# First batch's values in smaller pieces, last second weights loaded earlier, turned probabilities in another home

**Trace summary.** One profiled execution on the slowest core, in us unless ns is written; L12 is line 12 of the kernel. 1 busy time (PEld: TensorE's weight loads), 2 busy tenths in 40 slices (PEclk: granted clock), 3 DMA queues, 4 the chain that ended last, 5 costly groups with the idle time before them and its releaser, 6 DMA issues.

```text
span 887.2 us, 15896 instructions
## 1 busy us (share of the span) xinstructions
PE 863.7 (97%) x6017; PEld 811.4 (91%) x6017; DVE 578.7 (65%) x791; ACT 438.6 (49%) x1052; POOL 379.1 (43%) x373
## 2 busy tenths in 40 slices
PE   8899898999999999999999999999999999999998
PEld 6799898999899999999999999988899888998896
DVE  7653889999979998984113477676634447544444
ACT  4586644654556444545655554445533336333332
POOL 4696889845598563523732100023221315212110
PEclk9698999999999999999999999999999999999999
DMA  8946043221343111202102250100501001310012
GB/s 225 317 169 200 23 154 112 64 96 45 138 128 114 57 51 40 72 1 98 38 28 86 58 181 24 48 25 24 190 25 47 25 24 49 95 45 28 24 49 71
DMA packets 32556, 72.94 MB, mean 82 GB/s; under 512 B 3584, under 2 KB 13312, under 8 KB 32128
## 3 DMA queue, kind: packets, MB, share of 16 engines
q1 hardware_dynamic: 31536, 71.00, 25.5%
q10 hardware_dynamic: 944, 0.92, 0.3%
HBM read 62.47 MB, written 9.44 MB: 81 GB/s over the span
## 4 chain that ended last, share of the span: by engine, by line
PE 80%; POOL 8%; SPq 4%; DMA 3%; DVE 2%; issue 2%; ACT 1%; POOLq 0%; ACTq 0%; DVEq 0%
PE acc L2140 19%; PE hid L2177 19%; PE hid L2112 18%; PE acc L2194 14%; PE pa L2194 7%; POOL gl L1249 2%; POOL own L1211 2%; SPq L1062 2%; DMA wb_raw<-in_w1b_dram 2%; POOL apart L1224 1%; DVE x2l L1614 1%; POOL vd L1217 1%; PE pa L2043 1%; DMA own<-in_kc_dram 1%; SPq L1022 1%
## 5 line engine op out<-in xcount | busy, mean ns | idle before, releaser
L1249 POOL TENSOR_TENSOR gl<-relu,gh 128x288 fp32r<-128x288 f32 x128 | 134.8, 1056 | 154.9 <-PE acc L2140 109.5
L2112 PE MATMUL hid<-xh,wah 128*128 128x288 f32 x512 | 154.4, 303 | 2.1 <-POOL wal L1232 1.6
L2140 PE MATMUL acc<-gh,wbh 128*128 128x288 f32 (+1 forms) x512 | 154.1, 301 | 0.0
L2140 PE MATMUL acc<-gl,wbh 128*128 128x288 f32 (+1 forms) x512 | 151.9, 297 | 0.0
L2112 PE MATMUL hid<-xh,wal 128*128 128x288 f32 x512 | 151.8, 298 | 0.0
L2140 PE MATMUL acc<-gh,wbl 128*128 128x288 f32 (+1 forms) x512 | 151.7, 296 | 0.0
L2112 PE MATMUL hid<-xl,wah 128*128 128x288 f32 x484 | 142.9, 296 | 0.0
L1828 ACT ACTIVATE relu<-hid 128x288 f32<-128x288 f32 x128 | 52.6, 411 | 149.8 <-PE hid L2112 108.4
L2177 PE MATMUL hid<-x2h,wqh 128*128 128x384 f32 x336 | 113.2, 337 | 2.4 <-DVE odd L1650 2.4
L2177 PE MATMUL hid<-x2h,wql 128*128 128x384 f32 x336 | 113.2, 337 | 0.0
L2177 PE MATMUL hid<-x2l,wqh 128*128 128x384 f32 x336 | 112.8, 336 | 0.0
(11 more groups left out here) (199 smaller groups left out, 1781.7 us busy)
## 6 DMA issues: line engine op xcount, KB each, us to landing
w2b_raw<-in_w2b_dram SPq DMA_DIRECT2D x24, 512.0 KB, 3.5
kl<-in_kw_dram SPq DMA_DIRECT2D x6, 960.0 KB, 6.6
vl<-in_vw_dram SPq DMA_DIRECT2D x6, 960.0 KB, 5.0
x2T<-ystage SPq DMA_DIRECT2D x8, 576.0 KB, 3.0
own<-in_vc_dram SPq DMA_DIRECT2D x24, 160.0 KB, 2.3
x2raw<-x2T SPq DMA_DIRECT2D x10, 384.0 KB, 3.9
out_dram<-ostage SPq DMA_DIRECT2D x30, 128.0 KB, 2.4
own<-in_kc_dram SPq DMA_DIRECT2D x12, 288.0 KB, 3.0
```

The lines of the kernel that those rows point to most:

```text
L1249: g.tensor_tensor(out=gl[:, turn % LRING1, 0:NS], in0=relu[:, f % 2, :], in1=gh[:, turn % GRING1, 0:NS].bitcast(F32), op=ALU.subtract).the ...
L2112: one = pe.matmul(dst, w[:, f, d, :], x[:, j % XRING, d, :], start=i == 0, stop=i == 3 * KT - 1)
L2140: one = pe.matmul(acc[:, d, n], w[:, f, cols], g[:, turn % ring, n], start=(f == 0 and p == 0), stop=(f == FT - 1 and p == 2))
```

**Timings so far.**

| | before |
|---|---|
| median of 3 runs | 890.88 us |
| the profiled execution's own time | 888.98 us |
| its span | 887.2 us |
| TensorE busy | 863.7 us (97%) |
| VectorE, ScalarE, GpSimd busy | 65%, 49%, 43% |
| share of TensorE in the chain that ended last | 80% |

**Reference program.**

```python
def _attn_ref(q, k, v):                     # (4, 8, 576, 64)
    q_d, k_d, v_d = (t.reshape(B, H, 144, 4, D).mean(axis=3) for t in (q, k, v))
    out_up = np.repeat(sm_attn(q_d, k_d, v_d), 4, axis=2)
    mask = np.abs(pos[:, None] - pos[None, :]) < 4
    attn = softmax(np.where(mask, scale * q @ k.T, -1e9))
    return out_up + attn @ v
x = attn_out.transpose(0, 2, 1, 3).reshape(2304, 512)
g = s * np.maximum(x @ w_in, 0) ** 2 + b    # w_in (512, 2048)
x = g @ w_out                               # w_out (2048, 512)
h = x @ w_in2
out = (h - np.tanh(h)) @ w_out2
```

**Change tried.** The value and band loads of batch 0 bring each partition's row in pieces (1 KB for values, 2 KB for the band) from an array that is laid out piece by piece, where one row was 8 or 10 KB (8 KB for the second half of a band) in one piece. The loads of the second weights' last eight blocks wait for the summed values (`value_groups`) instead of the last use of the turned probabilities (`weigh`). `pT0`, the turned probabilities, moves from the room of `wbh` to that of `wah`'s last two blocks, and the making of these two waits for `weigh`. VectorE's low parts rank a little higher in the plan, and the plan counts 390 instead of 380 bytes per ns for the early loads.

```diff
+LATE_HIGH = 14
...
-            after = [("weigh", 0, 2 * NPAIR - 1)] if half and f0 >= 2 * WGROUP else [("dense_values", FOURS - 1)] if half and f0 >= WGROUP else []
+            after = [("value_groups", i) for i in range(2)] if half and f0 >= 2 * WGROUP else [("dense_values", FOURS - 1)] if half and f0 >= WGROUP else []
...
+        if not half and f >= LATE_HIGH:
+            after.append(("weigh", 0, 2 * NPAIR - 1))
...
-            o.add("DVE", 1.1, (-1, turn) if turn < 0 else (0, 0, 24), ("w1_low", f, half), [("w1_high", f, half), ("dense_add", NPAIR - 1)])
+            o.add("DVE", 1.1, (0, 0, 19), ("w1_low", f, half), [("w1_high", f, half), ("dense_add", NPAIR - 1)])
...
-    pT0 = behind("pT0", [P, 2, 2, NOW * 2 * TQ], *room_h)
+    pT0 = behind("pT0", [P, 2, 2, NOW * 2 * TQ], o_wah + 4 * KT * P * LATE_HIGH, o_wah + 4 * KT * P * FT)
...
-                sp.dma_start(val0[0:VROWS, half, :, :, :, :].rearrange("p k t h d -> p (k t h d)"), values0[half, :, :]
+                sp.dma_start(val0[0:VROWS, half, :, :, :, :].rearrange("p k t h d -> p (k t) (h d)"), values0[half, :, :, :].rearrange("c p n -> p c n")
                              ).then_inc(s_val0[half], 16)
...
-                    sp.dma_start((band0, band1)[u][e * HD:e * HD + BROWS, 0:EVEN[e], :, :].rearrange("p c h d -> p (c h d)"),
-                                 band[u, e, :, 0:EVEN[e] * DM]).then_inc(s_band[u], 16)
+                    sp.dma_start((band0, band1)[u][e * HD:e * HD + BROWS, 0:EVEN[e], :, :].rearrange("p c h d -> p c (h d)"),
+                                 band[u, e, 0:EVEN[e], :, :].rearrange("c p n -> p c n")).then_inc(s_band[u], 16)
...
                 if f0 >= 2 * WGROUP:
-                    r, m = bank("weigh", 0, 2 * NPAIR - 1)
-                    sp.wait_ge(s_full[r], m)
+                    sp.wait_ge(s_vsum[0], 2)
+                    sp.wait_ge(s_vsum[1], 2)
...
+                elif not half and f == LATE_HIGH:
+                    rw, mw = bank("weigh", 0, 2 * NPAIR - 1)
+                    sc.wait_ge(s_full[rw], mw)
```

More of the change, by code:

```diff
@@ L90 @@
 KEYS_POOL = (3,)
+VALUES_POOL = (0,)
 LPARTS = [(0, BLOCKS // 2), (BLOCKS // 2, 1)]
@@ L274, in run @@
                 seen = self.seen.get(step[0], 0.0) if step[0] != "load_stage" or step[1] == 0 else 0.0
-                dma_free = max(dma_free, start + 1.4) + kbytes / (380.0 if step[0] in SEEN and step[:2] != ("load_stage", 2) and step[:2] != ("load_stage", 3) else 300.0)
+                dma_free = max(dma_free, start + 1.4) + kbytes / (390.0 if step[0] in SEEN and step[:2] != ("load_stage", 2) and step[:2] != ("load_stage", 3) else 300.0)
                 end = dma_free + 0.6 + seen
@@ L333, in plan @@
         o.add("SP", 0.5, (0, 1, half), ("load_values0", half), kbytes=655)
-        o.add(*(("DVE", 1.7, (0, 0, 30)) if half else ("POOL", 4.0, (0, 3, half))), ("value_groups", half), [("load_values0", half)])
+        o.add(*(("POOL", 4.0, (0, 3, half)) if half in VALUES_POOL else ("DVE", 1.7, (0, 0, 30))), ("value_groups", half), [("load_values0", half)])
     o.add("SP", 1.0, (0, 1, 2), ("load_band0",), kbytes=885)
@@ L807, in build @@
     s_fours, s_fpair, s_fsum = [sem(f"s_fours{i}") for i in range(NPAIR)], sem("s_fpair"), sem("s_fsum")
-    s_vpair, s_vsum, s_pcv = sem("s_vpair"), [sem(f"s_vsum{i}") for i in range(2)], sem("s_pcv")
+    s_vsum, s_pcv = [sem(f"s_vsum{i}") for i in range(2)], sem("s_pcv")
     s_q1, s_val0, s_band = sem("s_q1"), [sem(f"s_val0{i}") for i in range(2)], [sem(f"s_band{i}") for i in range(2)]
@@ L925, in kept, with value_parts @@
         return slice(first_one, first_one + len(thirds_of(b, i)))
+    def value_parts(half):
+        t = val0[0:HG, half, :, :, :, :].rearrange("p k t h d -> p k t (h d)")
+        return t, vd[0:HG, :, half * NPAIR:(half + 1) * NPAIR, :].rearrange("p k h d -> p k (h d)")
     def wait_scaled(e, b, i):
@@ L1178, in gpsimd_program @@
             elif kind == "value_groups":
[L1179 to L1184, removed]
+                half, = key
+                g.wait_ge(s_val0[half], 16)
+                t, sums = value_parts(half)
+                g.tensor_tensor(out=t[:, :, 0:2, :], in0=t[:, :, 0:2, :], in1=t[:, :, 2:4, :], op=ALU.add).then_inc(s_vsum[half], 1)
+                g.wait_ge(s_vsum[half], 1)
+                g.tensor_tensor(out=sums, in0=t[:, :, 0, :], in1=t[:, :, 1, :], op=ALU.add).then_inc(s_vsum[half], 1)
             elif kind == "masks":
@@ L1330, in vector_program @@
             elif kind == "value_groups":
[L1331 to L1336, removed]
+                half, = key
+                ve.wait_ge(s_val0[half], 16)
+                t, sums = value_parts(half)
+                ve.tensor_tensor(t[:, :, 0:2, :], t[:, :, 0:2, :], t[:, :, 2:4, :], ALU.add).then_inc(s_vsum[half], 1)
+                ve.wait_ge(s_vsum[half], 1)
+                ve.tensor_tensor(sums, t[:, :, 0, :], t[:, :, 1, :], ALU.add).then_inc(s_vsum[half], 1)
             elif kind == "query_groups":
@@ L2064, in tensor_program @@
                 else:
-                    pe.wait_ge(s_vsum[hp // 2], hp // 2 + 1)
+                    pe.wait_ge(s_vsum[hp // 2], 2)
                 for kh in range(turned_in(b)):
@@ L2223 @@
     laid["fours0"] = laid["q0"].reshape(NPAIR, P, NOW * TQ, GROUP).transpose(0, 1, 3, 2).reshape(NPAIR, P, NOW_Q)
-    rows = _np.zeros((NSUB, 2, BROWS, PAIRED, HEADS, HD), v.dtype)
+    rows = _np.zeros((NSUB, 2, PAIRED, BROWS, HEADS, HD), v.dtype)
     for u in range(NSUB):
         for c in range(BLOCKS):
-            rows[u, c % 2, :BK, c // 2] = vp[0][:, u * NS + c * QB:u * NS + c * QB + BK].transpose(1, 0, 2)
-    laid["band"] = rows.reshape(NSUB, 2, BROWS, PAIRED * DM)
+            rows[u, c % 2, c // 2, :BK] = vp[0][:, u * NS + c * QB:u * NS + c * QB + BK].transpose(1, 0, 2)
+    laid["band"] = rows.reshape(NSUB, 2, PAIRED, BROWS, DM)
     tall = lambda t: _np.pad(t, [(0, 0)] * (t.ndim - 2) + [(0, VROWS - HG), (0, 0)])
-    laid["values0"] = tall(v[0].reshape(2, HEADS // 2, 2, HG, GROUP, HD).transpose(0, 3, 2, 4, 1, 5).reshape(2, HG, -1))
+    laid["values0"] = tall(v[0].reshape(2, HEADS // 2, 2, HG, GROUP, HD).transpose(0, 2, 4, 3, 1, 5).reshape(2, 2 * GROUP, HG, -1))
     fours = lambda t: t[1:].reshape(BATCH - 1, NPAIR, P, GROUPS, GROUP).transpose(0, 1, 2, 4, 3).reshape(BATCH - 1, NPAIR, P, STAGE)
```

**Estimate beforehand.** TensorE sets the end, almost without a gap after about 37 us, so time is won only in the first 110 us, with the transfer queue setting the pace up to 36 us. 890.9 - 3 - 2 = 886 us, range 880.5 to 890.5.

**After the run.** Run time went down by 1.1%.

The kernel after takes 880.37 us (median of 4 runs, 879.14 to 882.53), the kernel before, run beside it, 890.59: a ratio of 0.9887 [0.9862, 0.9913], 10.2 us less. The profiled executions differ by 8.2 us in span, 887.2 against 879.0.

The account below looks back on a forecast made before the run.

Parts of the forecast that it names:

- The term of the early loads: Between 80 and 110 us: last 2 MB of second weights come before 73 us, split in spare time; counted 2 us.
- The term of the pieces: First 36 us: value and band rows cut into 1 and 2 KB move at 330 GB/s; weight stream starts 3 us earlier.
- the smaller term: Between 80 and 110 us: the last second weights loaded earlier, counted 2 us against 3 us for the start.
- opposite case: At the start: only 48 or 72 rows to write to set the slow rate; 893 us, slower given 0.09.
- Its second step: At the start of the kernel: nothing is won by cutting the loads into pieces.
- its third: The 2 MB of weights, now queued ahead of the next batch's loads, cost 2 us.
- its first: Value and band loads: the slow rate comes from only 48 or 72 rows to write to, not piece size.
- What came back later: After 90 us: VectorE and GpSimd, near full, may give some of the gain back; no size given.
- The new home: Turned probabilities moved: delays only two splits, needed after 80 us; counted as nothing.

**Why the prediction was half right.**

**The main cause.** The time comes from the loads of the last eight blocks of second weights being issued by 46 us instead of at 73.6. Put alone into the kernel before (with the new home that they need, and one pair of VectorE's later steps held in its old order) they took it from 890.8 to 878.75 us, a gain of 12.0; with them alone taken back from the kernel after, it went from 880.4 to 896.39, where the loads left even later than before the change, at 80.98 us. Before the change the loads were issued at 73.61 us, the ninth block was rounded at 82.12, and the ninth output block started at 89.99, 11.75 us after the eighth. The plan, which has these loads wait for the last weighing (the last use of the turned probabilities), had put small attention products ahead of that block; the clock was granted at 0.66 on the mean from 80 to 90 us, and twelve products of the first layer took 2.90 us instead of 1.58. TensorE waited again, 1.57 us up to 102.20, for GpSimd's low part of a first weight, and the clock was granted at 0.83 from 100 to 110 us.

**The term of the early loads was mis-sized.** This is the step that failed in size: the prediction saw idle time and a slow clock between 80 and 110 us, but put the early loads at 2 us, because much of that "hangs on VectorE's late sums and stays". Put in alone, with the order held, they were worth 12.0 us. In the profiles of before and after nearly all of the loss in that stretch went: 2.75 of 3.2 us of idle time and all of the lower clock, 7.9 us together. What went wrong was to take the idle time and the slow clock of that stretch for losses that mostly had causes of their own. They had one cause: with nothing but the early loads and the new home put in, TensorE was busy for all of 80 to 110 us at a clock of 1.00. The trace of before had shown where to look: loads issued only at 73.61 us though the transfer engines were busy 0.23 of the time from 60 to 70 us, and then no output block between 80 and 89.99 us. The gap of 11.75 us between two output blocks, where the two before stood 4.0 us apart, points to the size of the loss; the 3.2 us of idle time do not.

**The term of the pieces was wrong in kind.** The prediction took the slow rate of the value and band loads, 160 to 231 GB/s against 340 to 414, for an effect of rows of 8 and 10 KB, and counted 3 us of earlier start, the larger of its two terms. In pieces the loads ran at 112 to 223 GB/s from 13 to 25 us, the values landed 1.4 us later, and the first layer's products began at 39.05 us instead of 36.70; with these loads alone put back into whole rows, the kernel took 879.71 us against 880.37 with pieces, no difference that the runs resolve. So the right direction came from the smaller term alone.

The prediction had named an opposite case: few rows to write to set the rate, nothing is won at the start, and the earlier weights cost 2 us in the queue. Its second step came, its third did not, and its first is not shown, as no run changed the number of rows. The trace's packet records of the kernel after bear on it: a band piece of 2 KB took 195 ns in the median from 18 to 21.5 us, and a weights piece of the same 2 KB 87 ns from 27 to 29 us, 48 rows against 128. But in the kernel before weights pieces of 2 KB took 169 ns from 21 to 23 us, while band rows of 8 and 10 KB moved beside them. What moves beside the slow loads is slow too; what limits them stays open, except that it is not the size of the piece.

The Trainium skill bears on this point: "SBUF — State Buffer", section "Door 1: The DMA port swizzle", says that a transfer's rate depends on how many of 16 memory ports its partitions reach, and that partitions 0 to 63 reach the same eight as 0 to 31. Half of the page's ceiling of 435 GB/s, 218 GB/s, is then an estimate for a load of 48 rows; the trace agrees, 184 to 234 GB/s and 220 on the mean from 33 to 39 us, while the second band loads ran. It does not cover the whole slow stretch: the values' 80 rows moved at 184 GB/s on the mean from 13 to 18 us, slower than the band's 48.

**What came back later.** The prediction said that VectorE and GpSimd, near full after 90 us, may give some of the gain back, at no stated price. Some of the lead did go, but the record shows another way: the first tile's results came 14.0 us earlier and the last only 8.1, since TensorE had put off attention work from the first tile to the second (50 products more between the results of the two). That part of the 14.0 us was never a gain. How the plan falls out was worth as much as a term of the sum: with the early loads alone the kernel took 885.65 us, with VectorE standing 7.91 us in front of a normalization that did not need what it waited for, and 878.75 with the normalization put first. The plan behind that step changed with it, so the 6.9 us are not all shown to be that one wait.

**The new home** of the turned probabilities was priced at nothing. No run isolated it. It came along in the run of 878.75 us, so that it cannot have cost much.

**What to carry to other kernels.**

Where the next block of the main stream is missing, look for the one load that it hangs on, and follow it from issue through every conversion to use, before adding up idle times; a load that waits for a buffer late in the program, with the queue nearly empty, is the first suspect. Where engines keep a planned order, such a load need not show as a wait: the plan fills the gap with other work, and the distance between two blocks of the stream tells what is missing. Before cutting transfers into other pieces, compare pieces of one size in a fast and in a slow stretch: if they are slow there at the same size, the size of the piece is not the cause. And where a program plans the order of work, an experiment that undoes one part changes the order elsewhere too: compare the plans, pin the step that moved, and run it again.

**What the runs showed of the hardware.**

Loads into 48 and 80 rows moved at 0.49 to 0.59 of the rate of loads into 128, and larger pieces did not change that. In the kernel after the queue moved 220 GB/s on the mean from 33 to 39 us, with the second band loads (48 rows, pieces of 2 KB), 184 from 13 to 18 us with the values (80 rows, pieces of 1 KB), and 372 from 27 to 32 us, when mostly weights came (128 rows, pieces of 2 KB). With whole rows of 8 and 10 KB it moved 123 to 229 GB/s from 13 to 24 us.

TensorE's granted clock fell although the engine looked 92% busy. Before the change it went from 2.4 to 1.2 GHz at 82.8 us: ahead of that lay products of 32 columns from 79.96 us on, with 0.75 us of idle time among them, in place of the stream of 288 columns. It rose again at 89.6 us, after twelve products of 288 columns that took 2.90 us instead of 1.58. It fell once more for 3.4 us at 103.3, behind waits of 0.73 and 1.57 us.
